# Where the split of expert 0's first weights and the last routing products stand in a fused retention and mixture-of-experts kernel

**Profile.** The page is one execution under the profiler, slowest core; times in us unless marked ns, Lnnn a source line. Parts: engine busy times, 40 slices in busy tenths (PEclk is TensorE's granted clock), DMA queues, the critical chain, the costliest instruction groups (busy, mean ns, idle before and its releaser), DMA issues.

```text
span 275.3 us, 5367 instructions
## 1 busy us (share of the span) xinstructions
PE 250.9 (91%) x2109; PEld 215.9 (78%) x2109; DVE 169.6 (62%) x361; ACT 107.4 (39%) x176; POOL 78.5 (29%) x70
## 2 busy tenths in 40 slices
PE   8699699497879988999999999999999999999990
PEld 3488588385769677898798799789879879989970
DVE  0445775876569996864857567477395665746311
ACT  2122335024246504562644626345264363544100
POOL 3564128245334640240024024021311402102111
PEclk9999979899789999999999999999999999999997
DMA  6999839943194582897194665836828547300010
GB/s 227 397 413 402 324 118 270 415 162 120 33 341 194 150 307 68 336 311 265 62 338 155 244 215 172 358 107 240 314 82 335 190 199 227 141 2 38 10 40 7
DMA packets 16666, 57.34 MB, mean 208 GB/s; under 512 B 2511, under 2 KB 2767, under 8 KB 16640
## 3 DMA queue, kind: packets, MB, share of 16 engines
q1 hardware_dynamic: 13248, 47.24, 47.7%
q0 software_dynamic: 3392, 9.74, 9.7%
HBM read 51.56 MB, written 6.82 MB: 212 GB/s over the span
## 4 chain that ended last, share of the span: by engine, by line
PE 74%; DVE 10%; DMA 5%; issue 4%; ACT 2%; POOL 1%; SPq 1%; POOLq 0%; DVEq 0%; ACTq 0%
PE ps L1194 27%; PE ps L1223 26%; PE ps L1062 5%; DVE w_lo L650 4%; DMA qkv_sb<-qkv 3%; PE ps L1099 3%; PE ps L1074 2%; PE ps L1173 2%; PE ps L1051 2%; PE ps L1190 2%; DMA x_sorted<-x_rows_sb,slot 2%; PE ps L1219 1%; DVE h_summed L874 1%; PE ps L1084 1%; DVE expert_row L695 1%
## 5 line engine op out<-in xcount | busy, mean ns | idle before, releaser
L650 DVE TENSOR_TENSOR w_lo<-w_raw,w_hi 128x1024 fp32r<-128x1024 f32 x64 | 80.0, 1261 | 16.8 <-ACT w_hi L524 16.8
L1194 PE MATMUL ps<-xT_split,w_hi 128*128 128x208 f32 (+3 forms) x448 | 75.3, 274 | 0.0
L1223 PE MATMUL ps<-w_hi,hT_split 128*128 128x512 f32 (+3 forms) x224 | 73.3, 397 | 0.1
L1194 PEld LDWEIGHTS ps<-xT_split,w_hi 128*128 128x128 f32 x448 | 68.4, 191 | 0.8
L524 ACT CAST w_hi<-w_raw 128x1024 fp32r<-128x1024 f32 x64 | 65.3, 1047 | 0.0
L1194 PE MATMUL ps<-xT_split,w_lo 128*128 128x208 f32 (+3 forms) x224 | 61.4, 274 | 0.0
L426 POOL DMA_INDIRECT out<-y_rows,scatter_idx x16 | 20.8, 1298 | 137.9 <-DVE y_rows L907 130.7
L1223 PEld LDWEIGHTS ps<-w_hi,hT_split 128*128 128x128 f32 (+3 forms) x224 | 39.8, 178 | 12.1 <-issue 0.8
L1223 PE MATMUL ps<-w_lo,hT_split 128*128 128x512 f32 (+3 forms) x112 | 44.1, 394 | 0.0
L1194 PEld LDWEIGHTS ps<-xT_split,w_lo 128*128 128x128 f32 x224 | 42.9, 191 | 0.0
L546 ACT ACTIVATE hT_split<-ps 128x416 fp32r<-128x416 f32 (+3 forms) x28 | 13.8, 493 | 37.3 <-PE ps L1194 37.3
(11 more groups left out here) (150 smaller groups left out, 285.2 us busy)
## 6 DMA issues: line engine op xcount, KB each, us to landing
w_raw<-w SPq DMA_DIRECT2D x64, 512.0 KB, 6.1
qkv_sb<-qkv SPq DMA_DIRECT2D x24, 512.0 KB, 7.0
c_attn_sb<-c_attn SPq DMA_DIRECT2D x1, 512.0 KB, 5.4
c_attn_sb<-c_attn SPq DMA_DIRECT2D x1, 292.0 KB, 6.5
out<-y_rows,scatter_idx POOLq DMA_INDIRECT x16, 3.2
x_sorted<-x_rows_sb,slot POOLq DMA_INDIRECT x12, 4.4
x_gathered<-x_sorted,gather_idx_sorted POOLq DMA_INDIRECT x12, 6.2
c_route_sb<-c_route SPq DMA_DIRECT2D x1, 185.0 KB, 9.5
```

The costliest lines, as they stand in the source:

```text
L650: V.tensor_tensor(w_lo[s % 2][:, half, at], raw[s % 2][:, half, at], w_hi[s % 2][:, half, at].bitcast(fp32), ALU.subtract).then_inc(w_rdy, 1)
L1194: last = MM(h_ps(u, i)[:, b, 0:n], w[par][:, 0, cols_], xs[:, u % 2, k, x, 0:n], start=(k == 0 and w is w_hi and x == 0), stop=(k == KD - ...
L1223: last = MM(d_banks[t][0:n, :], hT[:, k, x, at], w[par][:, 1, cols_], start=(k == 0 and w is w_hi and x == 0), stop=(k == KF - 1 and x == 1))
```

**Old kernel.**

- time, median of 3 runs: 280.45 us (279.89 to 281.08)
- the profiled execution: 277.5 us, span 275.3 us
- mean granted TensorE clock: 0.968 of full
- TensorE busy: 250.9 us (91%)
- VectorE busy: 169.6 us (62%)
- ScalarE busy: 107.4 us (39%)
- GpSimd busy: 78.5 us (28%)
- chain that ended last, by engine: PE 74%, DVE 10%, DMA 5%, issue 4%, ACT 2%

**Reference program.**

```python
for t in range(S):
    state = gamma * state + einsum('bhd,bhe->bhde', k[:, :, t], v[:, :, t])
    y[:, :, t] = scale * einsum('bhd,bhde->bhe', q[:, :, t], state)
x = y.transpose(0, 2, 1, 3).reshape(B, S, H * D)        # B=2, S=768, H*D=512
for s in range(S):
    e = argmax(logits[s]) if s == 0 or local_gate[s] < 0.5 else prev_e
    out[s] = softmax(logits[s])[e] * (relu(x[s] @ w1[e]) @ w2[e])   # 8 experts, 512 -> 1024 -> 512
```

**Change tried.** ScalarE makes each high piece at the end of the chunk before the one where it stood, behind that chunk's transpose copy. VectorE makes the low piece at the end of its chunk, behind the state update and the routing steps. The copy of the logits is parted from the copy of the rows, and behind the attention the exponentials go between the two. `route_a` waits for the exponentials of the group before only where it overwrites their input. In `up(0)` the four routing products move to later steps.

```diff
@@ -483,10 +483,12 @@
 
         @block.scalar
         def _(act):
-            def rows_out(m):
+            def logits_out(m):
                 act.wait_ge(xr_done, m + 1)
                 nc.scalar.copy(lgp[:, m % RING, :, :].rearrange("p (a m) e -> p a m e", a=2),
                                xl_ps[:, :, :, P:XL]).then_inc(l_ready, 1)
+
+            def rows_out(m):
                 if m >= RING:
                     act.wait_ge(x_out[m % RING], 16 * (m // RING))
                 nc.scalar.copy(xr[:, m % RING, 0:DM].rearrange("p (a m w) -> p a m w", a=2, m=2),
@@ -561,19 +563,21 @@
             nc.scalar.copy(idw[:, :, P:XL], idr[:, P:].rearrange("p (n e) -> p n e", n=HP)).then_inc(idw_ready, 1)
             for m in range(NX):
                 if m > 0:
+                    logits_out(m - 1)
                     rows_out(m - 1)
                 for g, ms in enumerate(GROUPS):
                     if ms[-1] + 2 == m:
                         keep_row(g)
                         exps(g)
-                if m in SPLIT_AT:
-                    w_high(0, 0, SPLIT_AT.index(m))
                 y_transposed(m)
+                if m + 1 in SPLIT_AT:
+                    w_high(0, 0, SPLIT_AT.index(m + 1))
             g = len(GROUPS) - 2
             x_high(0, 0)
             keep_row(g)
+            logits_out(NX - 1)
+            exps(g)
             rows_out(NX - 1)
-            exps(g)
             w_high(0, 1, 0)
             keep_row(g + 1)
             exps(g + 1)
@@ -657,7 +661,6 @@
                 dve.wait_ge(l_ready, ms[-1] + 1)
                 if g > 0:
                     dve.wait_ge(pr, (g - 1) * RP + PR["codes"])
-                    dve.wait_ge(ex_ready, g)
                 k.did(V.tensor_reduce(lg[:, 0:n, :], lgp[:, s0:s0 + n, :, :].rearrange("p g n e -> p g e n"),
                                       AX.X, ALU.add))
                 k.wait(1)
@@ -673,6 +676,8 @@
                 k.wait(4)
                 k.did(V.tensor_tensor(cand[:, 0:n, :], eq[:, 0:n, :],
                                       less8.unsqueeze(1).to_broadcast([P, n, NE]), ALU.mult))
+                if g > 0:
+                    dve.wait_ge(ex_ready, g)
                 k.did(V.tensor_tensor(lm[:, 0:n, :], lg[:, 0:n, 0:NE],
                                       mx[:, 0:n].unsqueeze(2).to_broadcast([P, n, NE]), ALU.subtract))
                 k.wait(6)
@@ -922,8 +927,6 @@
                     V.tensor_copy(tri[:, :], tri_f)
                     V.tensor_copy(base_b[:, :], base_row)
                     V.tensor_copy(ident_b[:, :], ident).then_inc(init, 1)
-                if m in SPLIT_AT:
-                    w_low(0, 0, SPLIT_AT.index(m))
                 if m % NC < NC - 1:
                     state(m)
                 for g, ms in enumerate(GROUPS):
@@ -937,6 +940,8 @@
                         if g == FIRST_PART:
                             first_part()
                         route_d(g)
+                if m in SPLIT_AT:
+                    w_low(0, 0, SPLIT_AT.index(m))
             g = len(GROUPS) - 2
             tile_meta(0, 0)
             x_low(0, 0)
@@ -1269,7 +1274,7 @@
             def last_rank():
                 rank(g + 1)
                 totals()
-            up(0, {(0, 1): rank_before_last, (0, 3): last_codes, (2, 1): last_cols, (2, 3): last_rank})
+            up(0, {(0, 2): rank_before_last, (1, 1): last_codes, (2, 3): last_cols, (3, 2): last_rank})
             down(0, 0)
             x_transpose(1, 0)
             sorted_places()
```

**Effect.** Faster: a run takes 3.2% less time than it did.

| | before | after |
|---|---|---|
| time, median of 4 runs | 280.17 us (276.88 to 281.08) | 269.90 us (269.32 to 270.82) |
| the profiled execution | 277.5 us, span 275.3 us | 270.14 us, span 267.9 us |
| mean granted TensorE clock | 0.968 | 0.980 |
| TensorE busy | 250.9 us | 247.9 us |

The kernel became faster: the ratio is 0.9675, with a 95% interval of 0.9585 to 0.9765, or 6.6 to 11.6 us. The two profiled executions lie 7.4 us apart, less than the medians do, since before's profiled execution was one of its quicker ones. What the traces explain is these 7.4 us. Ratios compare fast runs alone, without executions in a slower state at a lower granted clock, so they can differ from the ratio of two medians.

A forecast was written before the change was run, and what follows sets the result against it. Where the change acts, the prediction took TensorE to be held by VectorE's program order. Some 6 us of waits, 3 us of slow clock and 1 us in expert 0 were summed to 9.5 us: 271.0 us, range 267.5 to 275.5 us.

The forecast's parts named there:

- The three waits for the scan in chunks 5, 8 and 11: TensorE's waits for VectorE's scan of the routed experts, 9.4 us, were to shrink until 0.5 us was left.
- a fourth wait: One of four TensorE waits for the scan, 10.3 us in all, blamed on VectorE making low pieces ahead of it.
- The low piece behind the scan: Delays the next masking and the one-hot step, so TensorE waits about 1.5 us at each of the first two rank products.
- The slow clock: After each wait the clock falls for four to five microseconds, costing 1.6 to 1.7 us; 3 us were to be regained.
- The gather of expert 0's first rows: Follows group 1's rank with about 2.4 us of slack; expert 0 starts 8 to 9 us sooner, after about 1.5 us wait.
- Expert 0's first product: Its 0.96 us wait halves, the slow stretch behind may go, VectorE's chain shortens: 1 us more.
- later stages: Stages after expert 0's first product, taken as bound by TensorE, were to keep the gain.

**Why the prediction was right in its time, and where its steps missed.**

The main cause of the gain is that VectorE's scan, which carries the expert from token to token and on which TensorE's small `cols` product waits, no longer stands behind the split of a weight piece (a high part cast by ScalarE, then a low part, the difference, made by VectorE). With only the two parts of each piece moved the kernel took 0.969 of before's time, and TensorE's three waits for the scan fell from 9.4 to 2.9 us; with all the rest of the change and the pieces left in place it took 1.000. The change as a whole took 0.9675, 269.9 us, where 271.0 us was forecast with a range of 267.5 to 275.5 us.

- The three waits for the scan in chunks 5, 8 and 11, 9.4 us before, were forecast to fall to 0.5 us. This step missed. They fell to 4.3 us (0, 3.36 and 0.94 us). In chunk 8 another wait stood right behind: ScalarE's rows of chunk 6 reuse the place of chunk 0's, and the scatter of chunk 0's rows to DRAM took 7.20 us to land, where it had taken 4.15 us before. The forecast saw the scatter only on the way to the gather. With places of their own for three more chunks of rows this wait was 0. (The forecast also put a fourth wait, of 0.8 us behind the attention, down to the low pieces; none stands ahead of it, and it stayed at 0.82 us.)
- The low piece behind the scan was forecast to delay the masking and so to cost TensorE about 1.5 us ahead of each of its first two `rank` products (the small products behind `cols`). This missed too, the other way: 0.36 us and none. At the first the low piece took no longer than alone, 1.19 us; it was GpSimd's product beside it that was held up (2.44 us in place of 1.04). At the second the mechanism is real, but hidden by the scatter's wait, during which GpSimd's products ran out. Once the scatter's wait was taken away, by more places for rows, it cost 2.53 us, and with the third piece moved out of that chunk as well it was gone and the kernel took 266.6 us. By luck the two misses offset each other: 3.5 us of waits were forecast to be left in these places, and 4.7 us were.
- The slow clock was forecast to give back 3 us. Of four stretches at 0.57 to 0.68 of full clock one was left (0.66, behind the wait of chunk 8), but a new one of 0.70 to 0.73 appeared in expert 1's first product, where TensorE came 1.5 us later to the small count product inside it. Three stretches of 1.6 to 1.7 us less one of 1.5 makes some 3.4 us. The size was right; that a new stretch would come in was not in the forecast.
- The gather of expert 0's first rows was forecast to end last ahead of expert 0, with a wait of about 1.5 us, and expert 0 to start 8 to 9 us sooner. The wait was 1.02 us, and the start 7.3 us sooner (69.98 against 77.27 us), of which 0.5 us came from the start-up of the run.
- Expert 0's first product was forecast to give 1 us more, and later stages to keep it. Expert 1 did begin another 1.3 us sooner, but 1.5 us went back in its first product. With the weight pieces left in place and all else changed, the trace has the same pair, 1.54 us won and 1.53 us lost. Behind that point all eight kernels traced agree within 0.5 us.

The step that failed is thus what the scan itself waits for in chunk 8 once no weight piece stands ahead of it. That the time came out so close was luck in part: what was left there, 3.36 us, took the place of the 3 us put down to the two `rank` products. The forecast of 9.5 us is also nearer to the timed difference, 9.1 us by the ratio (6.6 to 11.6 us by its interval), than to the 7.4 us between the two traces. In two later series the kernel before had medians of 278.4 and 278.3 us in place of 280.2, and runs this few can't say which is the better figure.

Not settled: whether the later routing products help or hurt below 1%. In the traces the pieces alone reach the counts of expert 1 in 62.7 us and the whole change in 64.9 us, but the timed ratios, 0.9692 and 0.9675, don't differ. What sets off the low clock in expert 1 was not isolated either: both kernels with the later products that showed it had waits of 0.2 and 0.4 us for the low pieces in expert 0's second layer, but the two kernels with more places for rows had these waits too and kept the full clock there. Those two had a stretch at 0.70 and 0.71 in expert 0's first product instead (70 to 75 us), where the kernel after had 1.00.

**What to carry to other kernels.**

On an in-order engine, put the short step that another engine waits for ahead of the long one that nobody needs yet; moving the high parts earlier gave 7.5 us in the trace, moving the low parts later 4.6 us, and both together 8.8 us, so the two gains don't add. When a wait of 4 us is taken away, look in the trace before for what would have ended within those 4 us anyway: here the reuse of a buffer behind a scatter, and a VectorE operation beside GpSimd's. A later start elsewhere can hide the cost of a change until the next wait is removed.

**What the runs showed of the hardware.**

- A VectorE operation with two SBUF inputs (the low piece, 1.2 us alone) ended about 1.1 us after the last of a series of GpSimd's back-to-back products. It took 3.10 us in the kernel before (ending at 51.01, GpSimd at 49.92), 5.83 us with only the high pieces early (48.03, against 46.95) and 3.92 us with more places for rows (49.15, against 48.05). The Trainium skill's page "SBUF — State Buffer", in "Who interferes with whom", says that such an instruction contends with a GpSimd instruction that reads SBUF, and that issue order decides which of the two blocks. The trace agrees that it blocks and doesn't share, since some 1.1 of its 1.2 us were still to run when GpSimd was done; here it was blocked by a whole series and not by one instruction, although its record starts 0.25 us ahead of the series in the worst case.
- It works the other way too: in the kernel after a GpSimd product of 1.04 us took 2.44 us beside a low piece of 1.19 us. Its record began 0.34 us ahead of the low piece's (30.49 and 30.83). With only the low pieces late, the same product began 0.35 us ahead (30.75 and 31.10) and took its 1.04 us, and the low piece took 1.78. So the starts in the trace don't tell which of the two will be held up; no run isolated what does.
- The first scatter of 128 rows took 4.15 us to land in the kernel before and 4.1 us with the weight pieces left in place and all else changed. In both the DMA engines had stood idle for some two microseconds (38 to 40 us before, 0 GB/s) and loads had started again one to two microseconds ahead of the scatter. In the six kernels with pieces moved it took 5.8 to 7.2 us; there the loads followed each other without a gap that long (after, a DMA share of 0.81 and 0.91 in the two microseconds ahead of it). From 35 to 40 us the share was 0.24 and 0.18 in the first two kernels and 0.65 to 0.76 in the six. Those six are also the ones without TensorE's wait of 2.56 us in chunk 5: with the wait the gap of the DMA engines went as well. That the loads are what slowed the scatter is read from the traces alone; no run isolated it.

The GpSimd product that was held up, of the kernel after:

```profile
30.49 2.44 POOL L384 TENSOR_TENSOR k_decayed<-qkv_sb,c_attn_sb 128x512 f32<-128x512 f32 x1 [3.18 <-PE ps L1104]
```

and the idle stretches of before and those ahead of the scatter after:

```profile
38.00:39.00 1.00, 1.00 (x12) 0.69 (x8) 1.00 (x5) 0.00 (x0) 0.00 (x0) 0.50 0.00 0
39.00:40.00 1.00, 1.00 (x18) 0.97 (x16) 1.00 (x6) 0.59 (x1) 0.75 (x1) 0.91 0.00 0
```

```profile
36.00:37.00 1.00, 1.00 (x11) 0.93 (x8) 0.83 (x2) 0.00 (x0) 1.00 (x1) 1.00 0.81 188
37.00:38.00 1.00, 1.00 (x25) 0.87 (x25) 0.54 (x2) 0.68 (x2) 1.00 (x2) 1.00 0.91 258
```
